# Attention by tiles of both heads over 256 keys in plain fp32, in place of single heads over 320 to 384 keys in high and low parts

**Profile.** How to read it: one execution, slowest core, us unless ns; L and a number is a source line. 1 busy time by engine, 2 the same in 40 slices (tenths; PEclk the granted TensorE clock), 3 DMA queues, 4 the chain that set the end, 5 groups by cost and what they waited for, 6 DMA issues and landing times.

```text
span 1023.6 us, 15945 instructions
## 1 busy us (share of the span) xinstructions
PE 905.1 (88%) x5008; PEld 786.5 (77%) x5009; DVE 433.4 (42%) x991; ACT 299.7 (29%) x665; POOL 332.2 (32%) x268
## 2 busy tenths in 40 slices
PE   3887888799999999999999999999924989888787
PEld 2776676689998989899999989899923767666665
DVE  6888878522222222222222222222262352554661
ACT  3887778411111101010111111011121432332431
POOL 5666557650400403104013040000066140444450
PEclk9999999899999999999999999999966989899989
DMA  8554437340020200202000003000017433444631
GB/s 210 106 123 102 100 85 245 106 156 0 1 82 0 82 0 0 82 0 78 4 0 0 0 17 148 0 1 1 1 47 296 172 113 123 153 149 144 230 106 40
DMA packets 71941, 84.49 MB, mean 83 GB/s; under 512 B 43039, under 2 KB 43039, under 8 KB 71905
## 3 DMA queue, kind: packets, MB, share of 16 engines
q1 hardware_dynamic: 67216, 72.99, 23.6%
q0 software_dynamic: 2240, 6.58, 1.7%
q10 hardware_dynamic: 2448, 4.49, 1.4%
HBM read 64.32 MB, written 12.65 MB: 75 GB/s over the span
## 4 chain that ended last, share of the span: by engine, by line
PE 71%; DVE 10%; issue 8%; ACT 5%; POOL 3%; POOLq 1%; DMA 1%; ACTq 0%; DVEq 0%; SPq 0%
PE ps L1226 26%; PE ps L1238 26%; PE ps L1332 7%; PE ps L1322 5%; PE ps L1183 2%; ACT pr L682 2%; DVE sc L882 2%; DVE k L874 1%; DVE qs L870 1%; DVE meta_mid L1089 1%; POOL w_hi L604 1%; POOL sorted_x L619 1%; ACT pth L694 1%; PE ps L1270 1%; PE ps L1311 1%
## 5 line engine op out<-in xcount | busy, mean ns | idle before, releaser
L732 ACT ACTIVATE ht_hi<-ps 128x384 fp32r<-128x384 f32 x128 | 63.0, 492 | 455.4 <-PE ps L1226 446.5
L1226 PE MATMUL ps<-xt_hi,w_hi 128*128 (+1 forms) x512 | 172.8, 338 | 4.0 <-DVEq L988 3.7
L1226 PE MATMUL ps<-xt_hi,w_lo 128*128 (+1 forms) x512 | 172.4, 337 | 0.2 <-issue 0.2
L1226 PE MATMUL ps<-xt_lo,w_hi 128*128 (+1 forms) x512 | 172.3, 336 | 0.0
L1004 DVE SCALAR_TENSOR_TENSOR ht_lo<-ps,ht_hi 128x384 fp32r<-128x384 f32 x128 | 71.4, 558 | 201.1 <-ACT ht_hi L732 201.1
L1011 DVE SCALAR_TENSOR_TENSOR y<-ps,pn,y 128x512 f32 x96 | 72.1, 751 | 196.3 <-PE ps L1238 196.3
L1238 PE MATMUL ps<-w_hi,ht_hi 128*128 128x512 f32 x384 | 150.9, 393 | 0.0
L1238 PE MATMUL ps<-w_lo,ht_hi 128*128 128x512 f32 x384 | 150.4, 392 | 0.0
L1238 PE MATMUL ps<-w_hi,ht_lo 128*128 128x512 f32 x384 | 149.4, 389 | 0.0
L585 POOL TENSOR_SCALAR w_hi<-raw 128x4096 fp32r<-128x4096 f32 x7 | 25.5, 3642 | 319.7 <-PE ps L1238 315.7
L1226 PEld LDWEIGHTS ps<-xt_hi,w_hi 128*128 128x128 f32 x512 | 96.7, 189 | 5.7 <-issue 3.8
(11 more groups left out here) (152 smaller groups left out, 1600.2 us busy)
## 6 DMA issues: line engine op xcount, KB each, us to landing
raw<-in_moe_w_dram SPq DMA_DIRECT2D x48, 1024.0 KB, 6.1
k<-k SPq DMA_DIRECT2D x32, 240.0 KB, 4.0
sorted_x<-fill SPq DMA_DIRECT2D x20, 258.0 KB, 4.5
xs<-sorted_x ACTq DMA_DIRECT2D x17, 258.0 KB, 3.8
qkv<-in_k_dram SPq DMA_DIRECT2D x16, 192.0 KB, 2.8
qkv<-in_q_dram SPq DMA_DIRECT2D x16, 192.0 KB, 4.4
qkv<-in_v_dram SPq DMA_DIRECT2D x16, 192.0 KB, 2.9
sorted_x<-fill POOLq DMA_DIRECT2D x1, 258.0 KB, 6.1
```

The source lines that it names most:

```text
L732: a_.activation(ht_hi[:, f, :], ps[:, f % 2, 0:CH], ACT.Relu).then_inc(h_hi, 1)
L1226: last = t_.matmul(ps[:, f % 2, 0:CH], w[hf][:, d, fc], x[:, xc], start=(d == 0 and z == 0), stop=(d == DT - 1 and z == 2))
```

**Old kernel.**

| what | before |
|---|---|
| median of 3 runs | 1024.18 us (1023.63 to 1024.18) |
| span of the profiled execution | 1023.6 us |
| PE busy | 905.1 us (88%) |
| DVE busy | 433.4 us (42%) |
| ACT busy | 299.7 us (29%) |
| POOL busy | 332.2 us (32%) |
| 50 to 75 us, of 25.00: PE, DVE, ACT, POOL | 20.11, 21.32, 20.32, 16.83 us |

**Task.**

```python
# q, k, v: (2, 8, 768, 64) fp32; n_global = 8, n_local = 96
scores = scale * np.matmul(q, k.transpose(0, 1, 3, 2))
rel = pos[:, None] - pos[None, :]
is_global = pos[None, :] < n_global
is_local = (rel >= 0) & (rel < n_local)
keep = is_global | is_local
dist = np.where(is_global & ~is_local, n_local, np.abs(rel))
scores = np.where(keep, scores - slopes[:, None, None] * dist, -1e9)
a = exp(scores - max); a = a / (a.sum(-1) + 1e-9)
x = np.matmul(a, v)                      # -> (1536, 512)
# dense: 4 experts, out += p[:, e] * (relu(x @ w1[e]) @ w2[e])
# routed: 8 experts, each token to the one its gate picks
```

**Patch.** A step becomes a tile of both heads: 6 a pair, 48 in all. Operands stay plain fp32: no low parts of queries, keys, values or probabilities, no second score matmul, one mixing matmul for each block of keys. A tile sees 256 keys: the last 96 of the tile before, the first 32 of all, and its own 128. The bias is one product with a table in which masked places hold a great distance. The lag from scores to the transposes goes from four steps to two tiles, and the loops over pairs are unrolled.

```diff
-    NW = KB + P
+    NW = 2 * P
-    LAG_NORM, LAG_TURN = 1, 4
-    PR_BUFS = 6
+    LAG_NORM, LAG_TURN, LAG_MIX, LAG_OUT = 1, 2, 3, 4
+    PR_BUFS = 3
+    TURN_AT = {0: 0, 1: 1, 3: 2, 4: 3}
+    COPY_AT = {1: 0, 2: 1, 4: 2, 5: 3}
+    BIAS_AT = {1: 0, 3: 1}
+    KEYS_AT = 2
@@ PE
+        def score(g, n):
+            at = NT * g + n
...
+            if at >= 2:
+                pe.wait_ge(biased, 2 * (at - 1))
...
+            for h in range(2):
+                q_ = q_t[g % 2][half(h), n * P:(n + 1) * P]
+                k_ = row[half(h), 0:P] if n == 0 else row[half(h), o:o + NW]
+                t_.matmul(ps[:, 2 * (at % 2) + h, 0:keys(n)], q_, k_, start=True, stop=True).then_inc(scored, 1)
+
+        def turn_p(at):
+            i = at % NT
+            pe.wait_ge(normed, 2 * at + 2)
+            if at >= 1:
+                pe.wait_ge(p_copied, at)
+            for h in range(2):
+                for kind in kinds(i):
+                    c = kind * P if i else 0
+                    last = t_.transpose(ps[:, 4, place_of(i, h, kind)], pr[:, at % PR_BUFS, h, c:c + P], ident[:, :])
             last.then_inc(p_turned, 1)
...
+            for kind in kinds(i):
+                for h in range(2):
+                    v_ = v_near[g % 2][:, i - 1, half(h)] if kind == 0 else v_own[g % 2][:, i, half(h)]
+                    last = t_.matmul(ps[half(h), 5 + grp % 2, (i % CT) * P:(i % CT + 1) * P], v_,
+                                     p_t[:, at % 2, place_of(i, h, kind)], start=(kind == kinds(i)[0]), stop=(kind == 1))
             last.then_inc(mixed, 1)
...
+        def body(g, n, last):
+            at = back(g, n, LAG_TURN)
+            if at is not None:
+                turn_p(at)
+            if n < NT:
+                score(g, n)
+            at = back(g, n, LAG_MIX)
+            if at is not None:
+                mix(at)
+            if n in TURN_AT and not last:
+                m = TURN_AT[n]
+                if g >= 1 or m >= 1:
+                    pe.wait_ge(qk_copied, 4 * (g + 1) + m)
+                turn(g + 1, m)
@@ DVE
+        def body(g, n, last):
+            if n < NT:
+                at = g * NT + n
+                if n == 0:
+                    dve.wait_ge(bias_set, 2 * (g + 1))
+                for h in range(2):
+                    m = 2 * n + h
+                    if at >= 2:
+                        dve.wait_ge(exped, 2 * (at - 2) + h + 1)
+                    dve.wait_ge(scored, 2 * at + h + 1)
+                    v_.tensor_tensor_reduce(sc[:, at % 2, h, 0:keys(n)], ps[:, 2 * (at % 2) + h, 0:keys(n)],
+                                            bias[g % 2][h][:, table(n)], -SCALE, 3e38, ALU.add, ALU.min,
+                                            nmax[:, g % 2, m:m + 1]).then_inc(biased, 1)
+            at = back(g, n, LAG_NORM)
+            if at is not None:
+                par, cols = at // NT % 2, slice(2 * (at % NT), 2 * (at % NT) + 2)
+                dve.wait_ge(exped, 2 * at + 2)
+                v_.tensor_scalar(rinv[:, 0, par, cols], rsum[:, par, cols], EPS, None, ALU.add).then_inc(eps_added, 1)
+            if n in COPY_AT and not last:
+                copy_turned(g + 1, COPY_AT[n])
+            if at is not None:
+                invert(at, cols, par)
...
@@ POOL
+        def body(g, n, last):
+            at = back(g, n, LAG_NORM)
+            if at is not None:
+                pool.wait_ge(inverted, at + 1)
+                for h in range(2):
+                    m = 2 * (at % NT) + h
+                    p = pr[:, at % PR_BUFS, h, 0:keys(at % NT)]
+                    g_.tensor_scalar(p, p, rinv[:, 1, at // NT % 2, m:m + 1], 1.0, ALU.mult, ALU.mult).then_inc(normed, 1)
+            if n == KEYS_AT and not last:
+                near_copy(g + 1)
+            if n in BIAS_AT and not last:
+                bias_table(g + 1, BIAS_AT[n])
...
@@ ACT
+        def body(g, n, last):
+            at = back(g, n, LAG_NORM)
+            if at is not None:
+                i, par = at % NT, at // NT % 2
+                if at >= PR_BUFS:
+                    act.wait_ge(p_turned, at - PR_BUFS + 1)
+                for h in range(2):
+                    m = 2 * i + h
+                    act.wait_ge(biased, 2 * at + h + 1)
+                    a_.activation(pr[:, at % PR_BUFS, h, 0:keys(i)], sc[:, at % 2, h, 0:keys(i)], ACT.Exp,
+                                  bias=nmax[:, par, m:m + 1], scale=-1.0, accum_out=rsum[:, par, m:m + 1]).then_inc(exped, 1)
+            at = back(g, n, LAG_TURN)
+            if at is not None:
+                cols = 2 * keys(at % NT)
+                act.wait_ge(p_turned, at + 1)
+                if at >= 2:
+                    act.wait_ge(mixed, at - 1)
+                a_.activation(p_t[:, at % 2, 0:cols], ps[:, 4, 0:cols], ACT.Copy).then_inc(p_copied, 1)
...
@@ DVE, before the loop
-        turn_lo(0, 0, 0)
-        turn_lo(0, 0, 1)
-        window(rel_f[:, :], key_f[:, :], ta[:, :], dist_keep[:, :], tc[:, :])
-        then(v_.tensor_scalar(keep_mask[:, :], tc[:, :], 1.0, -MASKED / SCALE, ALU.subtract, ALU.mult))
-        dve.sem_inc(tables, 1)
-        turn_lo(0, 0, 2)
-        turn_lo(0, 0, 3)
+        window(rel_f[:, :], key_f[:, :], ta[:, :], tb[:, :], tc[:, :])
+        then(v_.tensor_scalar(tc[:, :], tc[:, :], 1.0, -FAR, ALU.subtract, ALU.mult))
+        v_.tensor_tensor(dist[:, :], tb[:, :], tc[:, :], ALU.add).then_inc(tables, 1)
```

More of the change, by code:

```diff
@@ L211, in attention_and_experts @@
     k_in = sem("k_in")
-    v_in = sem("v_in")
+    v_in = [sem(f"v_in{i}") for i in range(2)]
     turned = sem("turned")
[L214 to L217, removed]
+    qk_copied = sem("qk_copied")
+    near_keys = sem("near_keys")
     slope_set = sem("slope_set")
-    bias_a = sem("bias_a")
     bias_set = sem("bias_set")
-    v_a = sem("v_a")
-    v_split = sem("v_split")
     scored = sem("scored")
@@ L324, in first_piece, with all_pairs, back @@
+    COPY_AT = {1: 0, 2: 1, 4: 2, 5: 3}
+    BIAS_AT = {1: 0, 3: 1}
+    KEYS_AT = 2
+    def all_pairs(body):
+        for g in range(PAIRS):
+            last = g == PAIRS - 1
+            for n in range(NT + (LAG_OUT if last else 0)):
+                body(g, n, last)
+    def back(g, n, steps):
+        at = g * NT + n - steps
+        return at if 0 <= at < PAIRS * NT and (n < NT or at >= g * NT) else None
     def first_piece(n):
-        size = -(-8 * 512 // STEPS)
+        size = -(-8 * 512 // NT)
@@ L327, in first_piece @@
         return slice(n * size, min((n + 1) * size, 8 * 512))
[L329 to L350, removed]
@@ L371, in in_psum, with keys, kinds, place_of @@
[L371 to L378, removed]
+    def keys(i):
+        return P if i == 0 else NW
+    def kinds(i):
+        return (1,) if i == 0 else (0, 1)
+    def place_of(i, h, kind):
+        j = len(kinds(i)) * h + (kind if i else 0)
+        return slice(j * P, (j + 1) * P)
+    def turned_to(g, m):
+        if m >= 2:
+            return q_t[g % 2][:, (m - 2) * CH:(m - 1) * CH]
+        return k_t[g % 2][:, CT * m:CT * (m + 1), 0:P]
@@ new lines, in turned_from, with wide_pairs @@
+    def turned_from(m, bank):
+        src = ps[:, bank, 0:CH]
+        return src if m >= 2 else src.rearrange("p (t c) -> p t c", c=P)
+    sc_wide = sc[:, :, :, :].rearrange("p a b c -> p (a b c)")[:, 0:WIDE]
+    pr_wide = pr[:, :, :, :].rearrange("p a b c -> p (a b c)")[:, 0:WIDE]
+    pt_wide = p_t[:, :, :].rearrange("p a c -> p (a c)")[:, 0:WIDE]
+    def wide_pairs(eng, body):
+        for g in range(2):
+            body(g, g)
+        with eng.Fori(1, PAIRS // 2) as it:
+            for par in range(2):
+                body(it * 2 + par, par)
@@ L428, in load_half, with next_pair @@
             sp.dma_start(raw[hf][:, DT:DT + FT, :], w2v[e, :, hf * FT:(hf + 1) * FT, :]).then_inc(w_in[hf], 16)
[L430 to L441, removed]
+        def next_pair(g):
+            sp.wait_ge(turned, 4 * g - 2)
+            load_k(g)
+            sp.wait_ge(turned, 4 * g)
+            load_q(g)
+            if g >= 2:
+                sp.wait_ge(mixed, NT * (g - 1))
+            load_v(g)
+        load_k(0)
+        load_q(0)
+        load_v(0)
+        next_pair(1)
         load_half(0, 0)
@@ L446, in _ @@
         sp.wait_ge(fill_ready, 1)
[L447 to L450, removed]
+        for g in range(2, PAIRS):
+            next_pair(g)
         for s in range(SLOTS - 1):
             sp.dma_start(sorted_tiles[s, :, :], fill[:, :]).then_inc(filled, 16)
-        sp.wait_ge(x_lo, 4 * PAIRS)
+        sp.wait_ge(x_lo, 2 * PAIRS)
         load_half(0, 1)
@@ L521, in bias_product @@
[L521 to L532, removed]
@@ L560, in _, with near_copy, bias_table @@
-        for part in range(2):
-            v_hi(0, 0, part)
-            v_lo(0, 0, part)
+        def near_copy(g):
+            wait_apart(pool, qk_copied, 4 * g + 1)
+            g_.tensor_copy(k_t[g % 2][:, 0:NT - 1, P:KB],
```

(275 more changed lines are left out.)

272 lines of the change are left out of this document (67 added, 205 removed).

**Estimate beforehand.** A ring through four engines, not busy time, was to pace attention at 180 us for 48 tiles. That is 8 us more, plus about 2 to drain, less about 6 at the start: +4, so 1028 us, range 1007 to 1050.

**After the run.** Change in run time: +3.4%.

The changed kernel took 1057.3 us (median of 4 runs, 1055.54 to 1063.6) beside 1023.9 us for the kernel before (4 runs): a ratio of 1.0339, 95% interval 1.031 to 1.0368. It is slower by 33 us, and outside the predicted range. The profiled execution has a span of 1053.9 us beside 1023.6 us.

What follows compares the result with a forecast made beforehand.

Steps and rivals of the forecast that it cites:

- Busy time: In attention, work per tile was to fall on every engine as low parts go, without setting the pace; no size given.
- A ring through four engines: In attention, each tile closes a loop of waits across engines that sets the pace: about 180 us for 48 tiles.
- The ring takes 3.5 to 4.1 us: Estimated loop time for one attention tile, about 3.75 us on average because the first tile of a pair is narrower.
- The two scores of 256 columns: PE's plain fp32 score matmuls within one attention tile's loop, estimated at 0.6 to 1.1 us.
- four transposes: PE's pipelined turning of probabilities within one attention tile's loop, estimated at 0.5 us.
- a product on POOL: One normalisation in attention, estimated at 0.48 us; two per tile make 0.96 us.
- a biasing: The second biasing on DVE within one attention tile's loop, estimated at 0.42 us, partly both.
- a copy of turned keys: Copy of turned q or k in four of six attention tiles, estimated at 0.5 us, on average 0.3.
- The start: Before attention: no splitting by DVE before the tables are made and one bias pass, saving about 6 us.
- the experts: Routed and dense experts were to keep their time.
- the sum: Whole kernel: attention 8 us longer, about 2 us more to drain, about 6 us saved early, in all +4 us.
- a risk, above 1045 us: Whole kernel: should PE idle enough to lose clock, the time goes above 1045 us; no separate chance given.

**Why the prediction was wrong.**

The prediction was 1028 us with a range of 1007 to 1050, and the kernel took 1057.3 us, 33 us more than before. The direction was right, the size was not. The cause of the measured outcome is a new dependence ring between the engines together with TensorE at half clock inside it. The ring closes within one tile: PE turns (transposes) the probabilities of tile n-2 and makes the scores of tile n, DVE biases these and only then inverts the sums of tile n-1, POOL multiplies tile n-1 by the inverse, and PE turns tile n-1. It replaced work by waiting and left the pace about where it was, 3.7 us for both heads of a tile after 3.6; the half clock made it 4.42 us. With the ring opened by inverting the sums ahead of the next biasing, the kernel took 972.7 us; with the ring closed but the clock held at full by 12 unused matmuls a tile, 1025.7 us.

1. Busy time falls on DVE, ACT and POOL, yet does not set the pace. Right: DVE fell from 433.4 to 349.5 us and the kernel became longer. The prediction had it fall on PE too, and this missed: PE's busy time rose from 905.1 to 923.0 us, because its instructions took longer at half clock. With the ring open and all work the same, PE fell to 859.0 us.

2. A ring through four engines sets the pace. Right but for their number (the measured chain runs over PE, DVE and POOL, and ACT is not on it), and shown twice: moving DVE's adding of eps and reciprocal ahead of the biasing brought attention from 4.42 to 2.65 us a tile, and turning the probabilities three tiles after the scores in place of two brought it to 2.60 us (970.5 us in all). Both figures hold the gain of the clock as well, which read 1.00 in both; of the 1.8 us, 0.7 are the clock by the run with 12 unused matmuls, and the other 1.1 the ring. No run has the ring open at half clock.

3. The ring takes 3.5 to 4.1 us, 3.75 on average. Right for full clock only: 3.73 us were measured with the clock held up, and 3.75 us in the one long stretch of the changed kernel's attention that ran at 1.00. The two scores of 256 columns with their latency were 0.70 us there, within the estimated 0.6 to 1.1, and 1.22 us at half clock; four transposes were 0.66 us there, estimated 0.5; a product on POOL was 0.478 us, estimated 0.48; a biasing 0.422, estimated 0.42; a copy of turned keys 0.55, estimated 0.5.

4. The start saves about 6 us, and the experts keep their time. The start saved 7.7 us, and what follows attention kept its time within 0.8 us.

5. The failed step: the sum took PE at full clock, and losing it was named only as a risk, above 1045 us, outside the likely case. In the profiled run the clock read 0.50 through nearly all of attention, a mean of 0.56, where it had been 0.98 before. Four transposes went from 0.66 to 1.12 us and the scores from 0.70 to 1.22 us, 1.0 us in the ring of a full tile, while the period grew by 0.7 us on average over all tiles; the first tile of a pair has narrower scores. 4.42 - 3.73 = 0.69 us over 48 tiles are 33 us; the runs gave 1057.3 - 1025.7 = 31.6 us. With the clock held at full the kernel took 1025.7 us, within 3 us of the predicted sum. In the profiled run of that kernel (span 1022.4 us) the start saved 6.8 us and attention grew by 5.5 us, where 6 and 10 were summed.

The sum had the warning in it. A ring of 3.7 us in which PE works 2.2 us (as measured at full clock: 0.59 us from the start of the transposes to that of the scores, 0.64 for the scores, 0.63 for mixing and 0.37 for turning queries or keys) leaves PE waiting for four tenths of attention. This loop has two paces: 3.75 us in the stretch at full clock, and 4.42 us over all of attention, most of it at half clock. At half clock PE's work fills most of it: the idle time ahead of the transposes is 41.9 us in 48 tiles, 0.87 us each, and PE is recorded busy for 81% of the time. Still the clock mostly stayed down. It fell at 12.7 us, while PE waited 2.8 us for the next keys to arrive; it rose at 149.2 us, after PE had worked without a gap since 145.8 us; it fell at 169.7 us, shortly after a wait of 2.0 us; and it was up once more from 193.6 to 197 us. Neither sign is enough by itself: PE also worked without a gap from 175.6 to 179.3 us and stayed at half clock, and a wait of 2.0 us ended at 157.3 us without a fall. The kernel before fell to 0.50 too, at 72.3 us, in a wait of 0.9 us, and was back at 1.00 after 3.4 us. The Trainium skill, TensorE: Matmul & The Clock Gate, in "The HAM clock gate", gives the clock two states, half and full, set by how busy the PE has recently been; the stretches here, at 0.50 and at 1.00, agree with the two states.

One thing stays open. In the four timed runs of the changed kernel, the profiled one among them, the recorded mean clock was 0.872, 0.943, 0.876 and 0.964, while the times lay within 0.8% of each other, the longest at the highest recorded clock. By the reading above a run with the clock up through attention should have taken about 1026 us. But the record can miss a stretch at half clock: in the kernel with the sums inverted first it read 1.00 between 15 and 16 us, while the two scores of 256 columns of a tile took 1.23 us, their time at half clock. So a high recorded mean does not show that the clock was up, and for the two runs recorded at 0.943 and 0.964 half clock is likely by their times but not shown. The reading rests on the profiled run, where in attention the recorded clock and the matmul durations go together, and on the runs with added matmuls. What exactly lets the clock fall or rise was not isolated.

**What to carry to other kernels.**

When work is removed from engines that hand tiles to each other, write down the order within each engine and walk from one instruction to the same instruction of the next tile: if the walk closes within one tile, its latency is the pace, however idle the engines are. Opening it can cost one change of order on one engine or one more tile of lag, here worth 85 us with the clock that came back. And where PE will wait in such a ring for a good part of each turn, price its share at both clocks before giving a range: here half clock was the case that came. Where the recorded clock and the durations of like matmuls differ, go by the durations.

**What was not expected.**

- Adding 576 matmuls made the kernel 31.6 us faster; adding 960 made it 27 us faster.
- With the ring open the same PE work ran at full clock without unused matmuls, so one edit on DVE gave back both the waiting (3.73 to 2.65 us a tile) and the clock (4.42 to 3.73).
- The recorded clock read 1.00 where the matmuls took their time at half clock (1.23 us for the two scores of a tile in place of 0.70).
- Plain fp32 scores cost little: each shows as two matmuls in the trace, and both heads' 256 columns with their latency took 0.70 us at full clock.
